# Weights loaded whole into the room of their low parts, and a new order of the lead-in

**Profile.** One profiled execution on the slowest core, in us unless ns is written; L12 is line 12 of the kernel. 1 busy time (PEld: TensorE's weight loads), 2 busy tenths in 40 slices (PEclk: granted clock), 3 DMA queues, 4 the chain that ended last, 5 costly groups with the idle time before them and its releaser, 6 DMA issues.

```text
span 652.6 us, 12896 instructions
## 1 busy us (share of the span) xinstructions
PE 635.3 (97%) x5141; PEld 606.6 (93%) x5141; DVE 524.9 (80%) x952; ACT 235.6 (36%) x470; POOL 85.3 (13%) x109
## 2 busy tenths in 40 slices
PE   6999899999999999999999999999999999999998
PEld 5898899999999999999999999999999999999897
DVE  6888986889979899789988899879997899239613
ACT  2576532244322542234322443225422343215310
POOL 1566231200001000010001000110000100010001
PEclk9999899999999999999999999999999999999999
DMA  8952224720253112630144202630136201110020
GB/s 189 269 126 61 72 63 91 141 85 13 40 134 89 55 38 34 162 98 1 42 107 97 84 25 37 148 107 15 39 55 151 86 2 20 30 37 1 5 33 36
DMA packets 123237, 47.65 MB, mean 73 GB/s; under 512 B 86799, under 2 KB 122410, under 8 KB 123178
## 3 DMA queue, kind: packets, MB, share of 16 engines
q1 hardware_dynamic: 113696, 34.23, 24.1%
q10 hardware_dynamic: 9482, 12.60, 5.8%
HBM read 37.37 MB, written 4.72 MB: 64 GB/s over the span
## 4 chain that ended last, share of the span: by engine, by line
PE 75%; DVE 14%; ACT 4%; issue 3%; SPq 2%; DMA 1%; ACTq 0%; POOL 0%; DVEq 0%; POOLq 0%
PE bank L944 8%; PE bank L950 7%; PE bank L945 7%; PE bank L974 6%; PE bank L978 6%; PE bank L973 6%; PE bank L924 4%; DVE cv L722 4%; PE bank L828 4%; PE bank L925 4%; PE bank L929 4%; PE bank L854 3%; PE bank L905 3%; PE bank L903 3%; PE bank L904 3%
## 5 line engine op out<-in xcount | busy, mean ns | idle before, releaser
L594 ACT ACTIVATE g_hi<-bank 128x384 fp32r<-128x384 f32 x96 | 47.5, 495 | 178.5 <-PE bank L950 178.5
L944 PE MATMUL bank<-x_hi,w_ch_hi 128*128 128x384 f32 x288 | 100.4, 349 | 0.6 <-ACT x_hi L583 0.6
L722 DVE SCALAR_TENSOR_TENSOR cv<-h,small_t,cv 128x384 f32<-128x384 f32 x128 | 81.5, 641 | 21.4 <-ACT cv L571 14.2
L945 PE MATMUL bank<-x_hi,w_ch_lo 128*128 128x384 f32 x288 | 97.0, 337 | 0.0
L762 DVE SCALAR_TENSOR_TENSOR g_lo<-bank,g_hi 128x384 fp32r<-128x384 f32 x96 | 52.1, 543 | 51.3 <-ACT g_hi L594 51.3
L974 PE MATMUL bank<-w_ch_lo,g_hi 128*128 128x384 f32 x264 | 89.0, 337 | 0.0
L973 PE MATMUL bank<-w_ch_hi,g_hi 128*128 128x384 f32 x264 | 88.2, 334 | 0.0
L489 POOL TENSOR_SCALAR_AFFINE_SELECT sc<-sc 128x512 f32<-128x512 f32 x48 | 31.7, 684 | 399.6 <-ACT sc L545 399.6
L683 DVE RECIPROCAL k_main<-decay 128x128 f32<-128x128 f32 x88 | 75.2, 910 | 2.6 <-PE bank L828 1.7
L924 PE MATMUL bank<-g_hi,w_out_hi 128*128 128x384 f32 x192 | 67.9, 354 | 6.5 <-DVE g_hi L738 6.1
L950 PE MATMUL bank<-x_lo,w_ch_hi 128*128 128x384 f32 x288 | 66.0, 337 | 0.0
(11 more groups left out here) (121 smaller groups left out, 1157.7 us busy)
## 6 DMA issues: line engine op xcount, KB each, us to landing
a_in<-in_alpha_dram SPq DMA_DIRECT2D x72, 96.0 KB, 2.3
q_in<-in_q_dram SPq DMA_DIRECT2D x72, 96.0 KB, 2.6
k_in<-in_k_dram SPq DMA_DIRECT2D x72, 96.0 KB, 2.5
v_in<-in_v_dram SPq DMA_DIRECT2D x24, 192.0 KB, 3.1
scratch<-scratch SPq DMA_DIRECT2D x128, 36.0 KB, 2.0
out_dram<-scratch ACTq DMA_DIRECT2D x24, 192.0 KB, 2.6
scratch<-in_moe_w_ch_dram ACTq DMA_DIRECT2D x9, 384.0 KB, 3.7
k_in<-in_k_dram SPq DMA_DIRECT2D x6, 192.0 KB, 4.9
```

What stands on the lines that cost most here:

```text
L722: nc.vector.scalar_tensor_tensor(out=cv[:, n % LAG, :], in0=h[:, tiles1(g, n) % NH, w + tap:w + tap + W], scalar=taps[:, tap, n:n + 1], in ...
L944: pe.matmul(dst, hi[:, wcols], x2_hi[:, c, :], start=c == 0, stop=False)
L945: pe.matmul(dst, lo[:, wcols], x2_hi[:, c, :], start=False, stop=False)
```

**Old kernel.**

| | before |
|---|---|
| median of the timed runs | 656.49 us |
| the profiled execution, and its span | 654.54 us, 652.6 us |
| PE busy | 635.3 us, 97% |
| DVE busy | 524.9 us, 80% |
| ACT busy | 235.6 us, 36% |
| POOL busy | 85.3 us, 13% |
| DMA read and written | 37.37 MB, 4.72 MB |

**Reference program.**

```python
# attention with decays: B=4, H=8, S=768, D=48
for t in range(S):
    state = alpha[:, :, t, :, None] * state + np.einsum('bhd,bhe->bhde', k[:, :, t], v[:, :, t])
    y[:, :, t] = np.einsum('bhd,bhde->bhe', q[:, :, t], state)
x = y.transpose(0, 2, 1, 3).reshape(B, S, H * D)        # 384 columns
# first MLP, d_ff 1024, with a convolution over 3 tokens as its gate
h = np.maximum(x @ w_in, 0.0)
...
x = h * (1 / (1 + np.exp(-conv_out))) @ w_out
# second MLP, d_ff 1536, behind a norm
xn = (x - mu) / np.sqrt(var + 1e-06) * g_ln
out = x + np.maximum(xn @ w_ch1, 0.0) @ w_ch2
```

**Change tried.** The four weights are loaded in full precision into one tensor, "loaded", that lies where the low parts lie, and the subtraction writes the low part over the loaded weight. So no piece waits for a borrowed place, and the waits that protected those places go. The scaling by the gain is done in the centring, by one VectorE instruction for each of three row tiles, and the matmul for the mean uses gain / 384 as its stationary operand. The values have a second buffer while the lead-in runs. The lists of the lead-in and of window 0 are new: fewer dummy matmuls, the reciprocals and q and k of chunk 4 in window 0, four of the six centrings in window 0, the splits of most of w_ch1 and w_ch2 behind the first MLP.

```diff
     def lead_in():
-        plan = [("keep", 4), ("a", 0)] + [("inv", (0, i)) for i in range(NI)] + [("qk", 0), ("small", 0), ("a", 1), ("keep", 8)]
-        beside = {0: [("stage", n) for n in IN[3:6]] + [("piece", IN[0]), ("piece", IN[1])],
...
-                plan.append(("keep", 8))
-        plan.append(("qk", AHEAD + 1))
+        plan = [("keep", 4), ("a", 0)] + inverses(0, 0, 1, 2, 3) + [("qk", 0), ("small", 0), ("a", 1), ("keep", 8)]
+        plan += [("sc", 0), ("kt", 0)] + inverses(1, 0, 1, 2, 3) + [("qk", 1)]
+        plan += several("stage", IN[3:6]) + several("piece", IN[0:2])
+        plan += [("a", 2), ("keep", 6), ("out", 0), ("upd", 0), ("state", 0), ("x", 0)]
+        plan += several("stage", OUT) + several("piece", IN[2:4]) + [("keep", 8)]
+        plan += [("sc", 1), ("kt", 1)] + inverses(2, 0, 1, 2, 3) + [("qk", 2)]
+        plan += several("stage", CH1[0:3]) + several("piece", IN[4:6])
+        plan += [("a", 3), ("keep", 2), ("out", 1)] + inverses(3, 0, 1) + [("upd", 1), ("state", 1), ("x", 1)]
+        plan += [("stage", CH2[0]), ("stage", CH1[3]), ("piece", OUT[0])]
+        plan += [("sc", 2), ("kt", 2)] + inverses(3, 2, 3) + [("qk", 3), ("border", 0)]
+        plan += several("stage", CH1[4:6]) + several("piece", OUT[1:3])
+        plan += [("out", 2), ("upd", 2), ("state", 2), ("x", 2)]
+        plan += [("sc", 3), ("kt", 3), ("a", 4), ("mean", CH1[0]), ("piece", OUT[3]), ("piece", CH2[0])]
+        plan += [("out", 3), ("upd", 3), ("x", 3), ("mean", CH1[1]), ("state", 3), ("piece", CH1[0])]
+        plan += several("stage", CH2[1:6])
         return plan
     def with_pieces(plan):
-        beside = {("hid", 0): [("mean", CH1[4]), ("piece", CH1[3])],
-                  ("hid", 1): [("mean", CH1[5]), ("piece", CH1[4]), ("stage", CH2[0])],
-                  ("hid", 2): [("piece", CH1[5])],
...
+        beside = {("hid", 4): [("mean", CH1[2])],
...
+                  ("hid", 7): [("mean", CH1[5])],
+                  ("gate", 3): [("inv", (last, 0))],
...
+                  ("gate", 6): [("inv", (last, 3))],
+                  ("gate", 7): [("qk", last)],
+                  ("proj", 7): [("piece", CH1[1])],
+                  ("cx", CT - 1): [("piece", CH1[2]), ("piece", CH2[1])],
+                  ("z", 1): [("piece", CH1[3])],
...
+                  ("z", 9): [("piece", CH2[5])]}
...
     def window(g):
+        if g == 0:
+            del beside["gate", LAG - 1], beside["proj", FT1 - LAG]
+            beside["proj", FT1 - 2] = [("kt", A), ("sc", A)]
+            beside["cx", CT - 1] = [("out", A), ("upd", A), ("a", Bc)]
+            beside["z", 0] = [("state", A), ("x", A)] + inverses(Bc)[:2]
...
-                ins = nc.scalar.activation(part, part, ACT.Copy, scale=gain[:, c:c + 1])
...
     def centre(n):
-                means = ps_mean[:, 0:CW].unsqueeze(1).broadcast_to([P, CT, CW])
-                nc.vector.tensor_tensor(held, held, means, ALU.subtract).then_inc(centred, 1)
+                for c in range(CT):
+                    held = raw[name][:, c * F2 + first:c * F2 + first + CW]
+                    nc.vector.scalar_tensor_tensor(out=held, in0=held, scalar=gain[:, c:c + 1], in1=ps_mean(t)[:, 0:CW],
+                                                   op0=ALU.mult, op1=ALU.subtract).then_inc(centred, 1)
...
+        with nc.sbuf_tensor("loaded", [P, sum(cols for name, cols in WEIGHTS)], F32) as loaded:
+            pass
...
+            wts[name] = [None, sb(name + "_lo", [P, cols], F32R)]
+            raw[name] = loaded[:, taken:taken + cols]
...
+        v_alt = scratch[:, HB:2 * HB].rearrange("p (h e) -> p h e", e=HP)
```

More of the change, by code:

```diff
@@ L58, in gated_attention_conv_mlp_kernel @@
             by_name[name].append((name, t, t * n, per * n, view[:, t:t + per, :]))
-    SLOTS = ("S0", "S1", "S2", "S3", "X0", "X1", "X2", "G0", "G1", "C0")
-    order = [("w_in", "G0"), ("w_in", "G1"), ("w_in", "C0"), ("w_in", "S0"), ("w_in", "S1"), ("w_in", "S2"),
[3 rows of a table removed]
[L65 to L68, removed]
+    pieces = [piece for name in ("w_in", "w_out", "w_ch1", "w_ch2") for piece in by_name[name]]
     NPIECE = len(pieces)
-    assert NPIECE == sum(len(v) for v in by_name.values())
     number = {(name, t, first): i for i, (name, t, first, m, src) in enumerate(pieces)}
     IN, OUT, CH1, CH2 = range(0, 6), range(6, 10), range(10, 16), range(16, 22)
+    BEFORE_MLP = 2
     AHEAD = 3
@@ L100, in lead_in, with inverses, several @@
-        plan.append(("qk", AHEAD + 1))
+        def inverses(n, *parts):
+            return [("inv", (n, i)) for i in parts]
+        def several(what, numbers):
+            return [(what, n) for n in numbers]
+        plan = [("keep", 4), ("a", 0)] + inverses(0, 0, 1, 2, 3) + [("qk", 0), ("small", 0), ("a", 1), ("keep", 8)]
+        plan += [("sc", 0), ("kt", 0)] + inverses(1, 0, 1, 2, 3) + [("qk", 1)]
+        plan += several("stage", IN[3:6]) + several("piece", IN[0:2])
+        plan += [("a", 2), ("keep", 6), ("out", 0), ("upd", 0), ("state", 0), ("x", 0)]
@@ L101, in lead_in @@
+        plan += several("stage", CH1[4:6]) + several("piece", OUT[1:3])
[3 more added lines that the diff above has]
+        plan += several("stage", CH2[1:6])
         return plan
     def with_pieces(plan):
-        beside = {("hid", 0): [("mean", CH1[4]), ("piece", CH1[3])],
-                  ("hid", 1): [("mean", CH1[5]), ("piece", CH1[4]), ("stage", CH2[0])],
-                  ("hid", 2): [("piece", CH1[5])],
[L108 to L116, removed]
+        last = AHEAD + 1
@@ new lines, in with_pieces @@
+        beside = {("hid", 4): [("mean", CH1[2])],
+                  ("hid", 5): [("mean", CH1[3])],
+                  ("hid", 6): [("mean", CH1[4])],
+                  ("hid", 7): [("mean", CH1[5])],
+                  ("gate", 3): [("inv", (last, 0))],
+                  ("gate", 4): [("inv", (last, 1))],
+                  ("gate", 5): [("inv", (last, 2))],
+                  ("gate", 6): [("inv", (last, 3))],
[3 more added lines that the diff above has]
+                  ("z", 1): [("piece", CH1[3])],
+                  ("z", 2): [("piece", CH2[2])],
+                  ("z", 4): [("piece", CH1[4])],
+                  ("z", 5): [("piece", CH2[3])],
+                  ("z", 6): [("piece", CH1[5])],
+                  ("z", 7): [("piece", CH2[4])],
@@ L180, in sem @@
             return ctx.enter_context(nc.semaphore(name))
-        wts = {}
-        for name, cols in (("w_in", CT * F1), ("w_out", FT1 * C), ("w_ch1", CT * F2), ("w_ch2", FT2 * C)):
-            wts[name] = (sb(name + "_hi", [P, cols], F32R), sb(name + "_lo", [P, cols], F32R))
+        WEIGHTS = (("w_in", CT * F1), ("w_out", FT1 * C), ("w_ch1", CT * F2), ("w_ch2", FT2 * C))
+        with nc.sbuf_tensor("loaded", [P, sum(cols for name, cols in WEIGHTS)], F32) as loaded:
+            pass
+        wts, raw, taken = {}, {}, 0
+        for name, cols in WEIGHTS:
+            wts[name] = [None, sb(name + "_lo", [P, cols], F32R)]
+            raw[name] = loaded[:, taken:taken + cols]
+            taken += cols
+        for name, cols in WEIGHTS:
+            wts[name][0] = sb(name + "_hi", [P, cols], F32R)
         ident = sb("ident", [P, P])
@@ L190, in gated_attention_conv_mlp_kernel @@
         gain = small_t[:, TAPS * FT1:NSM]
+        shares = sb("shares", [P, CT])
         HELD = NP * M * D
@@ L203, in gated_attention_conv_mlp_kernel @@
         sc = sb("sc", [P, 2, HB])
-        v_flat = v_in[:, :, :].rearrange("p h e -> p (h e)")
         state = sb("state", [P, NP, 2, D])
@@ L211, in gated_attention_conv_mlp_kernel @@
         xt_lo = sb("xt_lo", [P, CT, S], F32R)
-        with nc.sbuf_tensor("early", [P, 2 * CT * W + 2 * LAG * W], F32) as early:
-            pass
         x2_hi = sb("x2_hi", [P, CT, W], F32R)
@@ L217, in gated_attention_conv_mlp_kernel @@
         g_lo = sb("g_lo", [P, LAG, W], F32R)
-        even = sb("even", [P, P])
         stats = sb("stats", [P, TPW, 6])
@@ L229, in cut @@
             return slice(at[0] - n, at[0])
-        scratch = sb("scratch", [P, max(4 * SEG, 2 * CT * W)])
+        scratch = sb("scratch", [P, 2 * CT * W])
         turned = scratch[:, cut(CT * W)].rearrange("p (j c q) -> p j c q", j=TPW, c=CT)
@@ L237, in gated_attention_conv_mlp_kernel @@
         a_early = [a_in, h[:, :, :].rearrange("p i s -> p (i s)")]
[L239 to L245, removed]
+        k_alt = scratch[:, 0:HB]
+        v_alt = scratch[:, HB:2 * HB].rearrange("p (h e) -> p h e", e=HP)
         bank = [ctx.enter_context(nc.psum_tensor(f"bank{i}", [P, 512], F32)) for i in range(8)]
@@ L250, in gated_attention_conv_mlp_kernel @@
         ps_acc = [bank[5 + c] for c in range(CT)]
-        ps_mean = bank[6]
         def banks(n):
@@ L259, in a_slot, with loads, values, ps_mean @@
             return n % 2 if n <= AHEAD else 0
+        def loads(n):
+            return [a_slot(u) for u in range(n + 1)].count(a_slot(n))
+        def values(n):
+            return v_alt if a_slot(n) else v_in
```

(111 more changed lines are left out.)

**After the run.** Change in run time: +0.82%.

The changed kernel takes 659.97 us (median of 5 runs, 658.98 to 661.7) against 655.35 us (5 runs, 654.39 to 656.83): ratio 1.0082, interval 1.0067 to 1.0097. It is slower by 0.8%, and the forecast was faster. The profiled execution took 660.38 us, with a span of 658.6 us.

A forecast was written before the change was run, and what follows sets the result against it. The prediction took TensorE to bound the windows, with VectorE nearly the limit in window 0. It summed 9 - 3.6 - 1.7 - 1 + 2.9 = 5.6 us saved and predicted 651 us, 646.5 to 656 in 8 cases of 10.

The forecast's parts named there:

- The first hidden tile about 9 us earlier: Lead-in: with dummy steps, ScalarE's scaling and VectorE work gone, window 0's first product with w_in starts about 9 us earlier.
- The thinned dummy work lets the clock fall: Where the tiles start: TensorE's clock falls for some microseconds; part of the slower case, about 660 us, slower given 0.11.
- 3.6 us of reciprocals come back in window 0: Window 0: the fourth chunk's four reciprocals, 0.91 us each on VectorE, leave the lead-in and cost 3.6 us here.
- 1.7 us more for centring: Window 0: centring by three VectorE instructions instead of one, 1.24 instead of 0.95 us, costs 1.7 us over six pieces.
- Two of the four centrings that leave the lead-in: Lead-in: two of the four centrings move out, listed as part of what makes the first hidden tile about 9 us earlier.
- About 1 us where the decays of chunk 5 delay the second MLP: Window 0: the decays of chunk 5 now delay the second MLP's start, costing about 1 us.
- 2.9 us from moving the splits: Window 0: moving the splits away shortens two long VectorE instructions of the chain, 2.02 and 1.86 us, saving some 2.9 us.

**Why the prediction was wrong.**

**The main cause.** In the lead-in each engine works through a new list of steps. This list lets ScalarE issue weight loads sooner, as it can now that each piece has its own room, and they take the DMA engines from the attention's own loads: eleven of them were issued from 18 to 29.5 us, where it had been seven. The q of chunk 3, the last chunk of the lead-in, was issued at 23.90 us and landed after 13.8 us, where it took 6.2 us before; TensorE stood 9.2 us in front of the transposes of q, and VectorE waited 7.3 us for them. With seven weight loads issued later and the rest of the change kept (one split of the second MLP's weights moved with its load), TensorE waited for that q no more, only 2.0 us for VectorE, and the kernel took 652.34 us, ratio 0.9958 (0.9937 to 0.9980) to the kernel before, where the whole change had 1.0082 (1.0067 to 1.0097). The order of the loads turns slower into faster, worth 1.2% or some 8 us; what the one moved split has in it was not tried by itself.

**"The first hidden tile about 9 us earlier": the step that failed.** The forecast was that window 0's first matmul with w_in starts 9 us sooner, as dummies and VectorE's work leave the lead-in. It came 0.3 us later (51.06 against 50.72 us). The 9 us stood without a sum of their own, behind a list of work on TensorE, ScalarE and VectorE, and put the DMA engines at nothing, though the row of 16 to 32 us of before that the prediction read had them at a share of 1.03. What was to be read there: a third resource is full as well, and the change moves its queue. With the seven loads late the tile came at 43.42 us, 7.3 us earlier than before, so the 9 us were also a little high.

The Trainium skill, in "Trainium Kernel Development and Optimization", section "Key Constraints", states that DMAs issued from the different engines' queues all run on the same 16 DMA engines and interleave. The trace agrees: from 24 to 38 us the weights' queue took 72.4% of the engines and the chunks' queue 29.8%.

**"The thinned dummy work lets the clock fall": half right, for another reason.** This was part of the way to a slower kernel, priced at about 660 us, and the time did come out there, which was luck: the late q was not in it. The granted clock fell to 0.68 on average from 32 to 48 us, after TensorE had stood for 9.2 us. With 32 dummy steps put into that wait, and nothing else changed, the kernel took 657.5 us, still 0.35% (0.17 to 0.52) slower than before. From the transposes to the hidden tile the full clock saved 2.1 us: the clock is a part of the price of the late load, not a cause beside it.

**"3.6 us of reciprocals come back in window 0": right in size, in part by another way.** With chunk 4's reciprocals cut to one column each (the other columns left out) the kernel took 656.54 us, 3.4 us less than with the whole change, and the first MLP of window 0 was 3.3 us shorter. Only 1.2 us of these are shorter waits of TensorE; the other 2.1 us are TensorE's own work, which ran at a mean granted clock of 1.00 there instead of 0.96, after a last wait for VectorE of 1.08 us instead of 2.22. That the sum equals what the reciprocals last is partly luck.

**"1.7 us more for centring": right.** Three instructions of 256 columns took 1.25 us where one took 0.95, which is 1.8 us over six pieces.

**What the sum left out in window 0.** Two of the four centrings that leave the lead-in were a saving in the prediction, and nothing was set down for them in window 0. There VectorE's centring grew from 2.8 to 6.3 us in the first MLP (from three pieces to five), and TensorE, which the prediction itself calls the limit of the windows, got their matmuls for the mean (3.0 to 6.4 us of its time) and the eight transposes of chunk 4's q and k. VectorE's busy time did not grow (33.70 to 33.35 us), TensorE's did, from 34.64 to 38.82 us: that is 4.2 of the 4.4 us by which this stretch got longer. It is read from the trace; no run put these matmuls back.

**"About 1 us where the decays of chunk 5 delay the second MLP": too much.** Their transposes stand right ahead of its first matmul, from 93.24 to 93.65 us, which is 0.4 us.

**"2.9 us from moving the splits": the right mechanism, mis-sized, and given back.** The splits are GpSimd's subtractions that make the low parts of the weights; they were expected to stop holding up VectorE in window 0's first MLP. VectorE's groups from 51 to 88 us (busy us, mean ns), before and then after: L722 and L725 are the taps (the convolution's multiply-adds), L738 and L736 the rounding of the gate.

```profile
L722 DVE SCALAR_TENSOR_TENSOR cv<-h,small_t,cv 128x384 f32<-128x384 f32 x16 | 12.9, 809 | 2.6 <-ACT cv L571 1.8
...
L738 DVE CAST g_hi<-cv 128x384 fp32r<-128x384 f32 x8 | 5.9, 736 | 0.3
```

```profile
L725 DVE SCALAR_TENSOR_TENSOR cv<-h,small_t,cv 128x384 f32<-128x384 f32 x16 | 9.6, 599 | 1.5 <-ACT cv L579 0.7
...
L736 DVE CAST g_hi<-cv 128x384 fp32r<-128x384 f32 x8 | 2.9, 360 | 0.3
```

Here VectorE's taps and roundings got shorter by 3.3 + 3.0 = 6.3 us, more than the 2.9 us of the two long instructions in the chain. The splits now stand in the second MLP, where GpSimd's busy time from 90 to 132 us rose from 8.58 to 21.77 us. VectorE's groups there (L663 and L666 scan the decays, L697 and L700 scale q by them, L670 and L673 form a tiny product of 8 columns), before and then after:

```profile
L663 DVE TENSOR_TENSOR_SCAN decay<-decay,ident 128x128 f32<-128x128 f32 x8 | 3.4, 483 | 0.1
...
L697 DVE TENSOR_TENSOR q_hat<-q_hat,decay 128x512 f32<-128x512 f32 x1 | 0.7, 693 | 0.0
...
L670 DVE TENSOR_TENSOR ends<-decay,own 128x8 f32<-128x8 f32 x2 | 0.3, 168 | 0.1
```

```profile
L666 DVE TENSOR_TENSOR_SCAN decay<-decay,ident 128x128 f32<-128x128 f32 x8 | 5.1, 699 | 0.1
...
L700 DVE TENSOR_TENSOR q_hat<-q_hat,decay 128x512 f32<-128x512 f32 x1 | 2.0, 2006 | 0.0
L673 DVE TENSOR_TENSOR ends<-decay,own 128x8 f32<-128x8 f32 x3 | 2.0, 661 | 0.1
```

The scans lost 1.7 us, the product of q 1.3 us, and three tiny products 3 x (0.661 - 0.168) = 1.5 us, most of it in a single one of 1.40 us: 4.5 of the 6.3 us of VectorE's time came back. That this made the 1.7 us by which the stretch up to window 1 grew is read from the trace; it was not tried by a run.

The Trainium skill, in "SBUF — State Buffer", section "SBUF: two separate sides", states that VectorE and GpSimd contend for one shared pair of ports, which one instruction holds to its end. The trace agrees: the taps took 809 ns on average beside the splits and 599 ns without them, and a tap that started at 61.74 us, during a split that ran from 61.23 to 63.34 us, took 2.02 us, to 63.76 us.

**The account.** In the profiles the lead-in ends 0.3 us later, window 0's first MLP takes 4.4 us more, the stretch up to window 1 takes 1.7 us more, and the rest is 0.4 us shorter: 6.0 us, as the spans (658.6 against 652.6 us). Window 0's loss of 6.1 us stands where the prediction had 3.4 us (3.6 + 1.7 + 1 - 2.9), and the lead-in's gain of 9 us, which should have paid for it, was lost in the wait for q. So of the 11.6 us between the forecast (5.6 us faster) and the profiles (6.0 us slower), 9.3 us lie in the lead-in, 2.7 us in window 0, and 0.4 us go the other way.

**What to carry to other kernels.**

Where a change gives loads room of their own and issues them sooner, ask which transfers now start earlier and whose DMA time they take, and issue loads in the order in which their data is needed. Read the DMA share of a stretch beside the engines' busy times before calling one engine its limit. Work that leaves one stretch has to be set down in the stretch that it goes to, on every engine that does a part of it. Moving GpSimd's work away from one set of VectorE instructions puts it beside another.

**What was not expected of the hardware.**

A load of 192 KB that took 6.2 us before the change took 13.8 us when eleven weight loads of 384 KB, not seven, were issued around it (18 to 29.5 us), although the total rate from 24 to 38 us stayed the same (286 against 290 GB/s). Of the 13.8 us, 3.21 went by in the issuing instruction on SyncE, which took 0.58 us before. From 24 to 38 us the chunks' queue had 4161 packets for 0.79 MB, 190 bytes each, and the weights' queue 2985 packets for 3.20 MB, 1,072 bytes each: the queue with the small packets moved more packets and a fifth of the bytes.

A VectorE product of 8 columns, 168 ns when undisturbed, took 1.40 us from 95.41 us, while a GpSimd subtraction ran beside it from 94.94 to 96.78 us.
